# Attention in front of two feed-forward layers: transposing the probabilities as blocks of 64 rows

### What is the reference?

```python
def _attn_ref(q, k, v, f):
    scores = scale * np.matmul(q, k.transpose(0, 1, 3, 2))
    cum = np.cumsum(np.log(np.clip(f, 0.0001, 1.0)), axis=-1)
    decay = cum[:, :, :, None] - cum[:, :, None, :]
    scores = np.where(causal, -1000000000.0, scores + decay)
    attn = np.exp(scores - np.max(scores, axis=-1, keepdims=True))
    attn = attn / (np.sum(attn, axis=-1, keepdims=True) + 1e-09)
    return np.matmul(attn, v)

def _moe_ref(x, w_gate, w_val, w_out, rms_g):        # 2304 x 512, d_ff 1536
    xn = x / np.sqrt(np.mean(x * x, axis=-1, keepdims=True) + 1e-06) * rms_g
    g = xn @ w_gate
    return (g * (1.0 / (1.0 + np.exp(-g))) * (xn @ w_val)) @ w_out

def _moe2_ref(x, w_in, w_out):                       # d_ff 2048
    h = x @ w_in
    return (h * (1.0 / (1.0 + np.exp(-h)))) @ w_out
```

### Which lines change?

A tile's 128 rows are transposed as two blocks of 64 rows, one from each half of the partitions. Block b goes to 64 columns of bank b of a pair of banks; ScalarE copies bank 0 and VectorE bank 1. The transposes of a pair of heads are five groups (`first` is tiles 0 to 3, then tiles 4 and 5, tiles 6 and 7, the last tile, and the row factors), where there were eleven copies to be made before. A group in banks 4 and 5 waits until both engines have emptied both banks; the last tile uses banks 6 and 7. Both parts of `values` now stand at the end of a pair, behind the row factors. `pta`, which holds the transposed probabilities of the first 256 queries, is packed to three blocks a head.

```diff
@@ -50,8 +51,7 @@
 
 
 
-ORDER = ((4, 1), (5, 1), (6, 1), (7, 1), ("t0", 1), ("t1", 1), ("r0", 1), ("r1", 1), (2, 0), (3, 0))
-BY_ACT = frozenset((2, 4, 6, "t0", "r0"))
+ORDER = ((2, 1), (3, 1), ("rest", 1), ("rows", 1), ("first", 0))
 GUESS_PAIR = 10
 STEP_PAIRS = {11: ((0, 0), (0, 1), (0, 2)), 12: ((0, 3), (1, 0), (1, 1)), 13: ((1, 2), (1, 3))}
...
-AT_TURN = {turn: entry for entry, turn in TURN.items()}
-
-
-def by_scalar(turn):
-    return AT_TURN[turn][1] in BY_ACT
-
-
-def copies(turn, by_act):
-
-    return sum(by_scalar(t) == by_act for t in range(turn + 1))
+LAST_TURN = len(TURN)
+
+
+def tiles_of(entry):
+
+    if entry == "first":
+        return [(0, 0), (2, 0), (2, 1), (1, 0), (3, 0), (3, 1)]
+    if entry == "rest":
+        return [(TAIL, j) for j in range(NT)]
+    return [(2 * entry + hh, j) for hh in range(2) for j in range(entry + 1)]
+
+
+def turn_of_tile(s):
+
+    return "rest" if s == TAIL else "first" if s < 4 else s // 2
 
 
...
@@ -275,7 +280,7 @@
         cum = sb("cum", [P, SEQ], F32, setup)
         pick = sb("pick", [P, 2], F32, setup)
         setup.close()
-        pta = sb("pta", [P, 2, 2, QA], F32, att)
+        pta = sb("pta", [P, 2, 3, P], F32, att)
         ptb = sb("ptb", [P, 2, NT, QB], F32, att)
         probs = [sb(f"probs{s}", [P, WIDTH[s // 2] if s < TAIL else P * NT], F32, att) for s in range(TILES)]
...
-            return bank[:, 0:P * (i + 1)].rearrange("p (j q) -> p j q", q=P), pt_view(entry)
+        def turn_banks(entry):
+
+            at = 6 if entry == "rest" else 4
+            return banks[:, at:at + 2, :]
+
+        def turn_view(entry, b):
+
+            bank = turn_banks(entry)[:, b, 0:HP * len(tiles_of(entry))]
+            rows = slice(HP * b, HP * (b + 1))
+            if entry == "first":
+                return bank.rearrange("p (h k q) -> p h k q", h=2, q=HP), pta[:, :, :, rows]
+            if entry == "rest":
+                return bank.rearrange("p (j q) -> p j q", q=HP), ptb[:, b, :, P * NFULL - QA:QB]
+            at = P * entry - QA
+            return (bank.rearrange("p (h j q) -> p h j q", h=2, q=HP),
+                    ptb[:, :, 0:entry + 1, at + rows.start:at + rows.stop])
+
+        def rows_view(b):
+
+            if b == 0:
+                return turn_banks("rows")[:, 0, 0:QA], row_scale[:, 0:QA]
+            return turn_banks("rows")[:, 1, 0:QB], row_scale[:, QA:SEQ]
 
         def pt_free(p, entry):
 
-            return 2 * (p - 1) + (1 if entry in (2, 3) else 2)
+            return 2 * (p - 1) + (1 if entry == "first" else 2)
 
         def score_bank(p, g):
 
...
@@ -1106,7 +1106,7 @@
                     exps(p, 0)
                     exps(p, 1)
                 if p > 0:
-                    take_out(p - 1, 4)
+                    take_out(p - 1, 2)
...
                 if p > 0:
-                    take_out(p - 1, 6)
+                    take_out(p - 1, 3)
                 if p == GUESS_PAIR + 1:
                     exps(p, 1)
                     exps(p, 2)
                     exps(p, 3)
                 if p > 0:
-                    take_out(p - 1, "t0")
+                    take_out(p - 1, "rest")
                 if here:
                     exps(p, 4)
                     exps(p, 5)
                     if p == 0:
-                        take_out(0, 2)
+                        take_out(0, "first")
...
                 if p == NPAIRS - 1:
                     xb_high(0, "B21")
                     exps(p, 7)
-                    take_out(p, 2)
+                    take_out(p, "first")
                     exps(p, 8)
                 elif here:
                     exps(p, 7)
                     exps(p, 8)
                     if p > 0:
-                        take_out(p, 2)
+                        take_out(p, "first")
...
@@ -1368,8 +1358,10 @@
 
                 q0, nq = ((0, QA), (QA, QB))[part]
                 dve.wait_ge(pv_done, 2 * p + part + 1)
-                wait(dve, out_act, copies(TURN[p, "r0"], True))
-                dve.wait_ge(out_dve, copies(TURN[p, "r1"], False))
+                if part == 0:
+                    dve.wait_ge(out_act, TURN[p, "rows"] + 1)
+                else:
+                    dve.wait_ge(out_dve, TURN[p, "rows"] + 1)
                 at = (p // DC) * SEQ + q0
                 nc.vector.tensor_tensor(x_sb[:, p % DC, at:at + nq], banks[:, 6 + part, 0:nq], row_scale[:, q0:q0 + nq],
                                         ALU.mult).then_inc(x_done, 1)
@@ -1481,8 +1473,7 @@
             for p in range(NPAIRS + 1):
                 here = p < NPAIRS
                 if p > 0:
-                    take_out(p - 1, 3)
-                    take_first(p - 1)
+                    take_out(p - 1, "first")
                 if p == NPAIRS - 2:
                     normalise_x(0, 1, 0)
...
@@ -1491,7 +1482,7 @@
                     for r in range(4):
                         shift(p, r)
                 if p > 0:
-                    take_out(p - 1, 5)
+                    take_out(p - 1, 2)
                 if p == NPAIRS:
...
                 if here:
                     shift(p, 6)
                 if p > 0:
-                    take_out(p - 1, 7)
-                if p in MEAN_PAIRS:
-                    take_first_mean(MEAN_PAIRS.index(p), 0)
+                    take_out(p - 1, 3)
                 if here:
                     shift(p, 7)
                 if p > 0:
-                    take_out(p - 1, "t1")
+                    take_out(p - 1, "rest")
+                if p in MEAN_PAIRS:
+                    take_first_mean(MEAN_PAIRS.index(p), 0)
                 if 0 < p < NPAIRS - 1:
                     qk_round(p + 1)
                 if p in MEAN_PAIRS:
@@ -1517,7 +1508,7 @@
                 if p == NPAIRS - 1:
                     normalise_x(0, 0, 1)
                 if p > 0:
-                    row_scales(p - 1, "r1")
+                    row_scales(p - 1)
                 if here:
                     shift(p, 8)
...
@@ -1788,70 +1779,61 @@
                                                 cum[:, half * HALF:(half + 1) * HALF], start=True, stop=True)
                 last.then_inc(cum_spread, 1)
 
-            def turn_free(p, entry):
-
-                turn = TURN[p, entry] - 2
-                if turn >= 0:
-                    by_act = by_scalar(turn)
-                    pe.wait_ge(out_act if by_act else out_dve, copies(turn, by_act))
-
-            def transposes(p, s, entry, blocks):
-
-                pe.wait_ge(exped, TILES * p + s + 1)
-                turn_free(p, entry)
-                dst = turn_bank(p, entry)
-                for k, j in enumerate(blocks):
-                    last = nc.tensor.transpose(dst[:, P * k:P * (k + 1)], probs[s][:, P * j:P * (j + 1)], ident[:, :])
+            def taken(turn):
+
+                pe.wait_ge(out_act, turn + 1)
+                pe.wait_ge(out_dve, turn + 1)
+
+            def turn(p, entry):
+
+                tiles = tiles_of(entry)
+                pe.wait_ge(exped, TILES * p + tiles[-1][0] + 1)
+                if entry == "rest":
+                    wait(pe, x_done, 2 * p)
+                    if p == 0:
+                        pe.wait_ge(cum_taken, 5)
+                elif entry == "first" and p == 0:
+                    pe.wait_ge(cum_taken, 4)
+                else:
+                    taken(TURN[p, entry] - (2 if entry == "rows" else 1))
+                for k, (s, j) in enumerate(tiles):
+                    for b in range(2):
+                        rows = slice(HP * b, HP * (b + 1))
+                        last = nc.tensor.transpose(turn_banks(entry)[:, b, HP * k:HP * (k + 1)],
+                                                   probs[s][rows, P * j:P * (j + 1)], ident[rows, rows])
                 last.then_inc(transposed, 1)
-
-            def first_transposes(p):
-
-                pe.wait_ge(exped, TILES * p + 2)
-                if p > 0:
-                    wait(pe, x_done, 2 * (p - 1) + 1)
-                else:
-                    pe.wait_ge(cum_taken, 5)
-                for s in range(2):
-                    last = nc.tensor.transpose(first_turn_view[:, P * s:P * (s + 1)], probs[s][:, 0:P], ident[:, :])
-                last.then_inc(first_turned, 1)
 
             def row_factors(p):
 
                 if p == 0:
                     pe.wait_ge(same_head_made, 3)
                 pe.wait_ge(factors_spread, p + 1)
-                turn_free(p, "r0")
-                dst = turn_bank(p, "r0")
+                taken(TURN[p, 3])
+                dst = turn_banks("rows")
                 for i in range(NFULL):
                     both = spread[:, 2 * i:2 * i + 2, :].rearrange("p h d -> p (h d)")
-                    last = nc.tensor.transpose(dst[:, P * i:P * (i + 1)], both, ident[:, :])
-                last.then_inc(transposed, 1)
+                    nc.tensor.transpose(dst[:, i // 2, P * (i % 2):P * (i % 2 + 1)], both, ident[:, :])
                 pe.wait_ge(rest_scaled, p + 1)
```

(90 more changed lines are left out.)

1 line of the change is left out of this document (removed).

### What did one profiled run look like?

One profiled execution on the slowest core, in us unless ns is written; L12 is line 12 of the kernel. 1 busy time (PEld: TensorE's weight loads), 2 busy tenths in 40 slices (PEclk: granted clock), 3 DMA queues, 4 the chain that ended last, 5 costly groups with the idle time before them and its releaser, 6 DMA issues.

```text
span 983.0 us, 16362 instructions
## 1 busy us (share of the span) xinstructions
PE 972.3 (99%) x5807; PEld 891.2 (91%) x5807; DVE 648.1 (66%) x1259; ACT 449.8 (46%) x961; POOL 342.5 (35%) x326
## 2 busy tenths in 40 slices
PE   8999999999999999999999999999999999999998
PEld 5777777899999999999999999989989899898996
DVE  7878889778758797788781787705837048371441
ACT  6877786545254234344242343624616236152341
POOL 6777766504202564226233243120221202212022
PEclk9999999999999999999999999999999999999999
DMA  7668565386727666579469466341573425734212
GB/s 205 200 178 246 167 192 156 97 309 235 281 108 269 255 246 234 192 263 344 169 276 330 182 260 256 139 171 76 193 257 123 173 90 193 256 114 167 106 36 93
DMA packets 74144, 192.68 MB, mean 196 GB/s; under 512 B 8464, under 2 KB 38928, under 8 KB 67920
## 3 DMA queue, kind: packets, MB, share of 16 engines
q1 hardware_dynamic: 74064, 191.64, 54.9%
HBM read 150.12 MB, written 41.49 MB: 195 GB/s over the span
## 4 chain that ended last, share of the span: by engine, by line
PE 82%; ACT 1%; DVE 0%; issue 0%
PE banks L1925 20%; PE banks L1926 20%; PE banks L1927 20%; PE banks L2058 7%; PE banks L2057 7%; PE banks L2056 7%; PE banks L1804 0%; PE banks L1853 0%; ACT probs L987 0%; PE banks L1756 0%; DVE scratch L1604 0%; ACT xb L1029 0%; PE banks L2032 0%; PE banks L2033 0%; DVE x_sb L1624 0%
## 5 line engine op out<-in xcount | busy, mean ns | idle before, releaser
L1925 PE MATMUL banks<-xb,wu 128*128 128x384 f32 x864 | 288.9, 334 | 0.0
L1927 PE MATMUL banks<-xb,wu 128*128 128x384 f32 x864 | 288.7, 334 | 0.0
L1926 PE MATMUL banks<-xb,wu 128*128 128x384 f32 x864 | 288.6, 334 | 0.0
L861 POOL TENSOR_TENSOR wd<-stage_d,wd 128x512 fp32r<-128x512 f32 x84 | 119.1, 1423 | 468.8 <-ACT wd L1079 468.8
L1925 PEld LDWEIGHTS banks<-xb,wu 128*128 128x128 f32 x864 | 162.2, 188 | 0.3
L1926 PEld LDWEIGHTS banks<-xb,wu 128*128 128x128 f32 x864 | 162.2, 188 | 0.2
L1927 PEld LDWEIGHTS banks<-xb,wu 128*128 128x128 f32 x864 | 162.2, 188 | 0.0
L1172 ACT ACTIVATE scratch<-scratch 128x384 f32<-128x384 f32 x144 | 75.3, 523 | 113.0 <-DVE scratch L1562 51.1
L1181 ACT ACTIVATE hid_main<-scratch 128x384 fp32r<-128x384 f32 x144 | 72.2, 517 | 118.2 <-DVE scratch L1604 118.2
L1611 DVE TENSOR_TENSOR hid_main<-scratch,hid_main 128x384 fp32r<-128x384 f32 x144 | 88.3, 627 | 40.6 <-ACT hid_main L1181 36.3
L1079 ACT ACTIVATE wd<-stage_d 128x512 fp32r<-128x512 f32 x84 | 51.6, 630 | 135.3 <-PE banks L2058 100.3
(11 more groups left out here) (194 smaller groups left out, 1705.2 us busy)
## 6 DMA issues: line engine op xcount, KB each, us to landing
wu<-kept SPq DMA_DIRECT2D x48, 1792.0 KB, 10.2
stage_d<-w SPq DMA_DIRECT2D x84, 256.0 KB, 2.8
kept<-ws SPq DMA_DIRECT2D x14, 1024.0 KB, 5.3
kept<-wu SPq DMA_DIRECT2D x12, 768.0 KB, 4.6
qk_raw<-qk_t SPq DMA_DIRECT2D x14, 576.0 KB, 3.4
cum_b<-cum_dram SPq DMA_DIRECT2D x30, 256.0 KB, 4.4
kept<-xb SPq DMA_DIRECT2D x6, 1024.0 KB, 5.2
kept<-ws SPq DMA_DIRECT2D x8, 768.0 KB, 5.2
```

What stands on the lines that cost most here:

```text
L861: nc.gpsimd.tensor_tensor(wd[:, d % 2, 1, :], stage_d[:, d % 2, :], f32(wd[:, d % 2, 0, :]), ALU.subtract).then_inc(wd_split, 1)
L1925: nc.tensor.matmul(dst, w_hi_part, m_hi, start=start, stop=False)
L1926: nc.tensor.matmul(dst, w_hi_part, m_lo, start=False, stop=False)
L1927: return nc.tensor.matmul(dst, w_lo_part, m_hi, start=False, stop=stop)
```

### What were the times without the change?

| | |
|---|---|
| time, median of 3 runs | 984.57 us (984.16 to 984.75) |
| profiled execution, its span | 983.0 us |
| TensorE busy | 972.3 us (99%) |
| VectorE busy | 648.1 us (66%) |
| ScalarE busy | 449.8 us (46%) |
| granted TensorE clock, all 40 slices | 9 tenths or more |
| chain that ended last: TensorE's share | 82% |
| from 20 to 155 us: TensorE busy in each 15 us | 13.8 to 15.0 us |
| from 20 to 155 us: VectorE busy in each 15 us | 11.7 to 12.8 us |

### What was expected?

The prediction took TensorE's program to bound attention's pairs at 10.62 us, with a floor of about 9.8 us from VectorE and the values; 0.55 to 0.6 us less over 15 pairs gave 8.5 us off, 976 us, range 970 to 984.

### Did it help?

About level: a run takes 0.31% more time than it did.

The changed kernel takes 988.26 us, the median of 6 runs, against 984.75 us of the kernel before in the same comparison: ratio 1.0031, 95% interval 1.0018 to 1.0043. It is 3.5 us slower, where 8.5 us less had been forecast. Its six runs spread over 985.1 to 989.5 us, the kernel before's over 984.2 to 985.1 us, and the time goes with the mean granted TensorE clock: 989.5 us at 0.993, 988.6 at 0.995, 985.8 at 0.998 and 985.1 at 0.997. The profiled execution (span 987.5 us) is the one with 0.993, the slowest of the six; that of before (983.0 us) had 1.000.

What follows compares the result with a forecast made beforehand.

Steps and rivals of the forecast that it cites:

- TensorE hardly waits, so its program sets the pace of a pair.: In attention, TensorE's program was taken to set 10.62 us from one scaling of the output to the next.
- The pair of 10.62 us: Attention pair read in the profile before, from one output scaling to the next, 121.50 to 132.12 us.
- The price of a 64-row transpose, 0.08 to 0.11 us a couple: TensorE's transposes: a couple costs 0.08 to 0.11 us against 0.127 us a full one, freeing 0.4 to 1.2 us a pair.
- The circle of VectorE and the values, about 9.8 us: Scaling to last tile's copy on VectorE, 6.5 us, then value products, 0.87 and 2.28 us: no pair under about 9.8 us.
- pairs of about 10.0 us: Likeliest length of an attention pair after the change, 0.55 to 0.6 us less than before.
- Waits of 0.2 to 0.5 us a pair: TensorE would stand 0.2 to 0.5 us a pair before the row factors or the values.
- Times 15 pairs: The gain of 0.55 to 0.6 us a pair was multiplied by 15 attention pairs: 8.5 us off, 976 us.
- The way to the other side: Transposes: 0.13 us or more a couple frees nothing, last tile's copy wait stays, 0.35 us a pair: about 990 us; slower: 0.16.

### Why was the prediction wrong?

The changed kernel is 3.5 us slower (ratio 1.0031, interval 1.0018 to 1.0043); 8.5 us less had been forecast, 976 us in a range of 970 to 984. The forecast took TensorE's program for what sets the pace of all 15 pairs of heads. The transposes did get cheaper, but three things kept the gain back or turned it round.

First, and this makes the loss: in the two pairs of heads that also make the mean square of the next layer's input, the new order has TensorE wait 1.3 us for the last tile's copy and 0.5 us for the mean's, the clock falls in their wake, and each pair takes 2.2 to 2.3 us more than before. That is 4.5 of the 4.6 us by which attention ends later in the profiled executions. With the mean put into two other banks, and TensorE waiting for its copies only behind the value products, these pairs fell from 13.2 and 13.1 to 9.98 and 9.94 us and the kernel from 988.26 to 983.56 us.

Second, in the pairs in which GpSimd has squares to make, a circle between VectorE and GpSimd, in which no step waits for TensorE, takes 10.5 us before and 10.7 after. With VectorE's reciprocal alone no longer waiting for GpSimd, the changed kernel fell to 982.49 us, and with the mean moved as well to 978.66 us.

Third, where neither holds a pair, the new order itself costs nearly as much as the halves give. With GpSimd's wait taken out everywhere (and in the changed kernel the mean moved), a common pair takes 10.20 us in the kernel before, 10.69 with the new order and full transposes (for those of tiles 0 to 7), and 9.93 with the new order and halves: 0.49 us lost, 0.76 gained, 0.27 left, where 0.55 to 0.6 had been forecast.

Point by point:

- **"TensorE hardly waits, so its program sets the pace of a pair."** This is the step that failed. TensorE and the circle through GpSimd were nearly equal: with the wait for GpSimd taken out of the kernel before, its pairs of 10.5 us went to 10.2 and its time from 984.8 to 981.5 us. A TensorE that is busy for 99% only showed that it was no more than just behind. What the trace did show, and I did not look at, was the reciprocal's wait of 0.44 us for GpSimd in the middle of such a pair, and TensorE's own wait of 0.18 us for VectorE's copy behind it.
- **The pair of 10.62 us, from which the gain was counted.** It was not a common one. It is the only one of pairs 2 to 15 in which ScalarE changes its function table, twice, 1.28 us each, and in it TensorE waits 0.26 us for ScalarE's copy. It took 10.58 us in the changed kernel and 10.58 with the wait for GpSimd and the mean's waits gone, so taking work off TensorE did not shorten it; whether ScalarE holds it was not tested. The common pair took 10.2 us, and from there to about 10.0 is a gain of 0.2, not of 0.6.
- **The price of a 64-row transpose, 0.08 to 0.11 us a couple.** Right in kind and too high: it measured 0.069 us, against 0.127 us for a full block. Full blocks put back into the changed kernel gave 995.85 us, and into the one with the mean moved and GpSimd's wait gone 989.80 us, so the halves are worth 7.6 us in the first and 11.1 us in the second.
- **The circle of VectorE and the values, about 9.8 us, and pairs of about 10.0 us.** Right where nothing else holds a pair: with the mean moved and GpSimd's wait gone the common pair takes 9.93 us, and when ScalarE copied the last tile in VectorE's place it fell to about 9.54 us, 976.7 us in all.
- **Waits of 0.2 to 0.5 us a pair.** Too low. Waits of 0.36 and 0.37 us stand in a good pair, 0.73 us together; 1.10 and 0.32 in one that waits for GpSimd, and 1.94 and 0.32 in the worst of those. The pairs with a mean were not looked at, although the diff moves both of its halves: that is the term that turned a gain held back into a loss.
- **Times 15 pairs.** The gain was multiplied with all pairs as if they were alike. They aren't: seven pairs carry squares, four of them large ones, two carry a mean, and in the last four VectorE scales the next layer's input, where they stay at 10.6 to 11.1 us with the mean moved and GpSimd's wait gone too.
- **The way to the other side** was that the transposes would not get cheaper. The kernel was slower without that being so. The second half of it, that a wait for the last tile's copy stays, was true.
- **The clock was in no step.** In the changed kernel's profiled run the mean granted clock was 0.993, and in the value products behind the mean's waits it was 0.53 over 3 us. Matmuls without use in the waits kept it at 1.00 there and shortened the pairs with a mean to 12.4 and 12.1 us, but the whole stayed at 988.17 us. So the clock lengthens single pairs, and shortening the waits brings it back. It still is a part of the loss: the changed kernel's runs at 0.997 and 0.998 took 985.1 and 985.8 us, that at 0.993 took 989.5. How large a part isn't shown, for the useless matmuls also delay.

Of the new order itself, moving the first values behind the last tile cost 6.4 us when done alone in the kernel before (991.43 us), because they had covered the emptying of the two banks. Back in their place in the changed kernel they gained nothing (987.84 us), and on the kernel with the mean moved and GpSimd's wait gone they cost 4 us (982.91 us), for the last tile is then transposed later. How the 11.6 us that the change costs with full transposes divide between the values' place and the waits for both banks at once was not taken apart further. On equal terms the change is hardly worth more than nothing: the kernel before with GpSimd's wait taken out takes 981.47 us, the changed one with the same edit 982.49 us, and only with the mean moved is it ahead, 978.66 us; the mean was not moved in the kernel before.

### What carries over to other kernels?

Before a step on the busiest engine is made cheaper, look for the waits between the other engines in the same loop: an engine that waits 0.4 us for a third one in turn after turn can be the sign of a second circle of nearly the same length, and the cheaper step gains only down to that one. Take the length of a turn from several of them: here the one that was read was 0.4 us longer than the common one. Count the loop's turns by what else each carries, and read the diff for the rare turns with extra work in a shared bank, since there a small reordering cost more than the common turns gained. The lower clock behind the new waits was cured here by shortening the waits; work that only kept the engine busy raised the clock and gained nothing.

### What did the runs show of the hardware?

- Two 64-row transposes in the two row halves, each into its own bank, come every 0.065 to 0.069 us, a full 128-row float32 one every 0.127 us. The halves take two instructions for one (x6207 matmuls against x5807 over the whole kernel) and still little more than half the time.
- Behind waits of 1.31 and 0.47 us TensorE's granted clock was 0.53 over 3 us, near the lower of its two levels (1.2 GHz), and value products took 4.40 us in place of 2.85. Behind waits of 1.94 and 0.32 us it was 0.50 from 56 to 58 us. Where the waits were 1.10 and 0.32 us (75 to 92 us of the same trace) it stayed at 1.00, and so it did with one wait of 0.31 us.
- The changed kernel's six runs spread over 4.5 us (985.1 to 989.5), those of the kernel before in the same comparison over 0.9 us, with the mean granted clock between 0.993 and 0.998. With matmuls without use put into the waits the spread was 1.8 us at the same median.
